# One DMA for each weight block, v in halves, two loads under way, and met waits in TensorE's program

### What is the reference?

```python
for t in range(S):                       # gated linear attention
    state = alpha[:, :, t, :, None] * state + einsum('bhd,bhe->bhde', k[:, :, t], v[:, :, t])
    y[:, :, t] = einsum('bhd,bhde->bhe', q[:, :, t], state)
x = y as [3072 tokens, 384]
h = x @ w_in;  g = h - tanh(h);                          x = g @ w_out      # first layer
h = x @ w_in;  g = max(h, 0) + alpha2 * min(h, 0);       out = g @ w_out    # second layer
```

### What was edited?

Each weight block comes in one DMA instead of two (the arrays are joined on the host). v of tile 0 comes in two halves, issued ahead of blocks 4 and 6 instead of whole ahead of block 1. Up to block 12, SyncE waits before each of these loads until the last but one of them has landed. TensorE gets 96 waits on a semaphore that is met already ahead of its filling matmuls, and 14 such waits ahead of each of the half-slots 2 to 26 of tile 0 of the first layer.

```diff
--- before.py
+++ after.py
@@ -97,6 +97,8 @@
 
 FILLING = (DM, DM, DM)
 
+PADS_FIRST, PADS_BESIDE = 96, 14
+
 LEFT_OVER = [[[] for _ in range(HALF_SLOTS)] for _ in range(TILES)]
 LEFT_OVER[0][0] = [("KT", b) for b in range(B)]
 for _a in range(TILES - 1):
@@ -111,6 +113,8 @@
 
 
 W_EARLY = 13
+
+V_BEFORE = {4: 0, 6: 1}
 W_LO_FIRST = 3
 W_LO_GPSIMD = (4, 5, 6)
 W_LO_BESIDE = {0: [3], 1: [7], 2: [8], 9: [9], 11: [10], 17: [11], 18: [12], 22: [13], 23: [14], 24: [15]}
@@ -177,7 +181,7 @@
         eng.wait_ge(sem, value)
 
 
-def attention_mlp(nc, q, q_first, a_odd, k, v, alpha, w_in1, w_out1, w_in2, w_out2, alpha2, x1, out):
+def attention_mlp(nc, q, q_first, a_odd, k, v, alpha, w1, w2, alpha2, x1, out):
     with ExitStack() as ctx:
         def sb(name, shape, dt=F32):
             return ctx.enter_context(nc.sbuf_tensor(name, shape, dt))
@@ -304,6 +308,7 @@
         g_cleared = sem("g_cleared")
         const = sem("const")
         ld_s, ld_v, ld_x = sem("ld_s"), sem("ld_v"), sem("ld_x")
+        ld_v_first = both("ld_v_first")
         ld_a, ld_q, ld_k = lanes_and_rest("ld_a"), lanes_and_rest("ld_q"), lanes_and_rest("ld_k")
         ld_w = [[sem(f"ld_w{which}_{f}") for f in range(NF)] for which in range(2)]
 
@@ -430,9 +435,14 @@
                     sp.dma_start(q_early[64 * hh:64 * hh + D, xs, hh, :],
                                  q[hh * D:hh * D + D, cols].rearrange("p (x t) -> p x t", x=XL)).then_inc(ld_q[lane], 16)
 
+            def load_first_v(lane):
+
+                cols = slice(XL * VP * lane, XL * VP * (lane + 1))
+                sp.dma_start(v_t[:, cols], v[0:C, cols]).then_inc(ld_v_first[lane], 16)
+
             def load_v(a):
 
-                past(sp, st_done, LANES * a)
+                sp.wait_ge(st_done, LANES * a)
                 sp.dma_start(v_t[:, :], v[bass.ds(a * C, C), :]).then_inc(ld_v, 16)
 
             def move_k_turned():
@@ -480,10 +490,7 @@
                 load_v(a)
 
             def load_weights(which, f):
-                w_in, w_out = ((w_in1, w_out1), (w_in2, w_out2))[which]
-                to = raw(which, f)
-                sp.dma_start(to[:, 0:DM], w_in[f * 128:(f + 1) * 128, :]).then_inc(ld_w[which][f], 16)
-                sp.dma_start(to[:, DM:2 * DM], w_out[f * 128:(f + 1) * 128, :]).then_inc(ld_w[which][f], 16)
+                sp.dma_start(raw(which, f), (w1, w2)[which][f * 128:(f + 1) * 128, :]).then_inc(ld_w[which][f], 16)
 
             def tile_of(t, i):
 
@@ -504,13 +511,26 @@
             def store(i):
                 past(sp, acc_read, KT * (i + TILES + 2))
                 sp.dma_start(tile_of(out, i), out_t).then_inc(stored, 16)
+
+            early = []
+
+            def two_under_way():
+
+                if len(early) >= 2:
+                    sp.wait_ge(early[-2], 16)
 
             for lane in range(LANES):
                 load_lane(lane)
             for f in range(NF):
                 if f == 1:
                     sp.wait_ge(scored[0], 3)
-                    load_v(0)
+                if f in V_BEFORE:
+                    two_under_way()
+                    load_first_v(V_BEFORE[f])
+                    early.append(ld_v_first[V_BEFORE[f]])
+                if f < W_EARLY:
+                    two_under_way()
+                    early.append(ld_w[0][f])
                 load_weights(0, f)
                 if f == W_EARLY - 1:
                     load_tile(1)
@@ -659,9 +679,10 @@
                     pe.wait_ge(prob_cleared[lane], 3)
                     pe.wait_ge(placed[lane], PLACED if lane == 0 else PLACED // 2)
                 if (lane, i) == (0, 0):
-                    pe.wait_ge(ld_v, 16)
+                    pe.wait_ge(ld_v_first[0], 16)
                     pe.wait_ge(copied[0], FAR_COPIES)
                 if (lane, i) == (1, 0):
+                    pe.wait_ge(ld_v_first[1], 16)
                     pe.wait_ge(placed_vector, PLACED // 2)
                 if lane == 1:
 
@@ -676,7 +697,7 @@
                     pe.wait_ge(state_made, STATES * a)
                     pe.wait_ge(q_last, 2 * (n + 1))
                     pe.wait_ge(q_copied, 2 * (n + 1))
-                    pe.wait_ge(ld_v, 16 * (a + 1))
+                    pe.wait_ge(ld_v, 16 * a)
                     pe.wait_ge(placed[LANES], PLACED * (n + 1))
                     pe.wait_ge(copied[LANES], FAR_COPIES * (n + 1))
 
@@ -772,9 +793,16 @@
                     elif what == "ST":
                         state_product(a, i)
 
+            def pad_page(count):
+
+                for _ in range(count):
+                    pe.wait_ge(g_cleared, 1)
+
             def layer(h, which, t, i):
                 what, f = LAYER[h]
                 n = t * NF + f
+                if is_tile(t, 0) and 2 <= h < Y_AT:
+                    pad_page(PADS_BESIDE)
                 if what == "in":
                     if which == 1:
                         pe.wait_ge(w_lo_made, len(W_LO_VECTOR) + f + 1)
@@ -816,6 +844,7 @@
 
             pe.sem_inc(out_done, 2)
             pe.wait_ge(g_cleared, 1)
+            pad_page(PADS_FIRST)
             for width in FILLING:
                 pe.matmul(acc[:, 1, 0:width], g[:, 0, 0:128], g[:, 0, 0:width], start=True, stop=True)
             pe.wait_ge(zeroed, 3)
@@ -1017,7 +1046,7 @@
             def weights(which, slices):
 
                 for f in slices:
-                    act.wait_ge(ld_w[which][f], 32)
+                    act.wait_ge(ld_w[which][f], 16)
                     if which == 1:
                         act.wait_ge(out_done, NF * (TILES - 1) + f + 3)
                     act.activation(w_hi[:, f, :], raw(which, f), ACT.Copy).then_inc(w_hi_made, 1)
@@ -1520,10 +1549,8 @@
         "k": padded(k),
         "v": v_pairs,
         "alpha": np.ascontiguousarray(ordered(padded(alpha))),
-        "w_in1": blocks(moe_w_in[order]),
-        "w_out1": np.ascontiguousarray(moe_w_out),
-        "w_in2": blocks(moe2_w_in),
-        "w_out2": np.ascontiguousarray(moe2_w_out),
+        "w1": np.concatenate([blocks(moe_w_in[order]), moe_w_out], axis=1),
+        "w2": np.concatenate([blocks(moe2_w_in), moe2_w_out], axis=1),
         "alpha2": np.ascontiguousarray(moe2_alpha.reshape(NF, 128).T),
     }
     nc = bacc.Bacc("TRN2", target_bir_lowering=False, num_devices=1, dynamic_dma_scratch_size=1024)
```

### Where does the old version spend its time?

The page is one execution under the profiler, slowest core; times in us unless marked ns, Lnnn a source line. Parts: engine busy times, 40 slices in busy tenths (PEclk is TensorE's granted clock), DMA queues, the critical chain, the costliest instruction groups (busy, mean ns, idle before and its releaser), DMA issues.

```text
span 925.3 us, 22784 instructions
## 1 busy us (share of the span) xinstructions
PE 904.3 (98%) x9915; PEld 744.6 (80%) x9915; DVE 564.8 (61%) x724; ACT 327.2 (35%) x536; POOL 210.1 (23%) x193
## 2 busy tenths in 40 slices
PE   4799999999999999999999999999999999999998
PEld 3688788888888888887888888888888888888886
DVE  7888848656874776487344465555555555555553
ACT  6853633254344425433544521211211211212211
POOL 7654505332350434044214510000000000000000
PEclk8599999999999999999999999999999999999999
DMA  8532072034205312420081020100100100200000
GB/s 275 159 135 98 2 217 83 3 76 143 82 3 138 123 40 60 161 81 2 2 276 66 1 69 0 42 26 0 68 0 0 68 0 0 68 0 0 35 1 34
DMA packets 24965, 61.05 MB, mean 66 GB/s; under 512 B 3216, under 2 KB 11408, under 8 KB 22352
## 3 DMA queue, kind: packets, MB, share of 16 engines
q1 hardware_dynamic: 24672, 59.07, 20.3%
q10 hardware_dynamic: 208, 0.72, 0.2%
HBM read 46.15 MB, written 9.44 MB: 60 GB/s over the span
## 4 chain that ended last, share of the span: by engine, by line
PE 96%; POOL 1%; issue 1%; DMA 1%; ACT 1%; DVE 0%; POOLq 0%; DVEq 0%
PE ph L798 28%; PE ph L746 15%; PE acc L807 14%; PE acc L811 14%; PE acc L808 14%; PE ps L567 4%; PE ps L650 1%; POOL k_t L1354 1%; PE ps L561 1%; DMA q_early<-q 1%; PE ps L554 1%; PE py L650 1%; PE ph L650 0%; PE py L729 0%; POOL k_t L1347 0%
## 5 line engine op out<-in xcount | busy, mean ns | idle before, releaser
L1015 ACT ACTIVATE g_hi<-g 128x512 fp32r<-128x512 f32 x192 | 121.2, 631 | 424.2 <-PE acc L811 335.5
L1274 DVE TENSOR_TENSOR g_lo<-g,g_hi 128x512 fp32r<-128x512 f32 x192 | 142.1, 740 | 193.8 <-ACT g_hi L1015 193.1
L807 PE MATMUL acc<-g_hi,w_lo 128*128 128x512 f32 x576 | 226.3, 393 | 0.0
L798 PE MATMUL ph<-x_hi,w_hi 128*128 128x512 f32 x576 | 224.5, 390 | 0.0
L798 PE MATMUL ph<-x_lo,w_hi 128*128 128x512 f32 x576 | 224.3, 389 | 0.0
L811 PE MATMUL acc<-g_lo,w_hi 128*128 128x512 f32 x576 | 224.3, 389 | 0.0
L808 PE MATMUL acc<-g_hi,w_hi 128*128 128x512 f32 x576 | 224.2, 389 | 0.0
L746 PE MATMUL ph<-x_hi,w_lo 128*128 128x512 f32 (+1 forms) x579 | 165.6, 394 | 0.6 <-DVE w_lo L1249 0.5
L807 PEld LDWEIGHTS acc<-g_hi,w_lo 128*128 128x128 f32 x576 | 108.1, 188 | 23.0
L798 PEld LDWEIGHTS ph<-x_hi,w_hi 128*128 128x128 f32 x576 | 108.1, 188 | 22.9
L798 PEld LDWEIGHTS ph<-x_lo,w_hi 128*128 128x128 f32 x576 | 108.1, 188 | 22.8
(11 more groups left out here) (154 smaller groups left out, 624.6 us busy)
## 6 DMA issues: line engine op xcount, KB each, us to landing
v_t<-v SPq DMA_DIRECT2D x6, 1024.0 KB, 6.4
a_t<-alpha SPq DMA_DIRECT2D x5, 1024.0 KB, 7.3
k_t<-k SPq DMA_DIRECT2D x5, 1024.0 KB, 5.2
x<-x_out SPq DMA_DIRECT2D x6, 768.0 KB, 8.1
x_in<-x SPq DMA_DIRECT2D x6, 768.0 KB, 4.9
kT<-trees SPq DMA_DIRECT2D x64, 64.0 KB, 2.0
q_w<-q SPq DMA_DIRECT2D x10, 384.0 KB, 5.4
out<-prob SPq DMA_DIRECT2D x5, 768.0 KB, 3.8
```

The costliest lines, as they stand in the source:

```text
L798: mm = pe.matmul(ph[:, f % 2, :], w_hi[:, f, kt * 128:(kt + 1) * 128], x[:, kt, :], start=False, stop=(x is x_lo and kt == KT - 1))
L807: pe.matmul(acc[:, m, :], w_lo[:, f, part], g_hi[:, f % 2, :], start=(f == 0), stop=False)
L1015: act.activation(g_hi[:, f % 2, :], g[:, f % 2, :], ACT.Copy).then_inc(g_hi_made, 1)
L1274: dve.tensor_tensor(g_lo[:, f % 2, :], g[:, f % 2, :], g_hi[:, f % 2, :].bitcast(F32), ALU.subtract).then_inc(g_lo_made, 1)
```

### How fast was the old version?

| | before |
|---|---|
| median of 3 runs | 927.08 us |
| profiled execution, its own time | 926.99 us |
| its span | 925.3 us |
| TensorE (PE) busy | 904.3 us (98%) |
| VectorE (DVE) / ScalarE (ACT) / GpSimd (POOL) busy | 564.8 / 327.2 / 210.1 us |
| PE idle by the view of waits, "issue", score groups of L567 | 5.7 us, 4 times, the longest 1.8 us |
| instruction queue q8 | 69 packets, 1.13 MB |
| one half-slot of the layer at 59.00 to 62.43 us | 0.23 us a matmul, nine of them |

### What was predicted before the run?

VectorE's 1.63 us of idle time was taken to bound the gain ahead of the layers, and TensorE the last 800 us. With some 0.7 us added and the waits free, 927.08 - 2.3 = 924.8 us, range 920.8 to 929.0.

### Did it help?

Change in run time: +1.0%.

After takes 937.26 us (median of 6 runs, 933.49 to 937.51) against 927.04 us for before in the same sessions (6 runs, 925.58 to 927.53). The ratio is 1.0105, with a 95% interval of 1.0094 to 1.0116: slower by 10.2 us. The profiled execution has a span of 935.8 us against 925.3 us. TensorE is busy 905.6 us (904.3 before), so nearly all of the difference is idle time of TensorE. A record is one matmul in the trace. A page is a block of the instruction stream that is fetched as a whole; how long it is here is read from the runs further down.

A forecast was written before the change was run, and what follows sets the result against it.

The forecast's parts named there:

- The price of a wait: Ahead of the filling matmuls: 96 waits at an estimated 20 ns take 1.92 us, within 1.91 us free, and cost nothing.
- strongest way to the other side: Waits of 50 ns or more: first scores 2.9 us late, tile 0 2.5 us more, 930.2 us; chance of slower 0.22.
- the gain of 2.3 us: Ahead of the layers' steady work: at most 1.63 us from fewer TensorE stops, plus 0.7 us up to the first Y product.
- The 14 waits of a half-slot are hidden behind its nine matmuls: Tile 0, 25 slots: 14 waits take 0.28 us against nine matmuls of 2.04 us, so the queue should hide them.
- The last 800 us are unchanged: The last 800 us of the kernel are TensorE-bound and stay as they were.
- The reading of the first tile: Score groups: 6.4 us of TensorE stops are instruction pages queued behind weight loads; with two loads under way most go.
- The weights are needed late enough: Held-back loads: the halves of v and the weights are needed late enough; no cost was put in the sum.
- VectorE's idle time of 1.63 us: Over 15.2 us ahead of the layers' steady work, VectorE idles 0.19 + 0.92 + 0.52 us, capping what a never-stopping TensorE gains.

### Why it came out slower

The main cause is the added waits, not the loads: with the one DMA a block, the halves of v and two loads under way, but no waits, the kernel took 927.61 us (ratio to before 1.0006); with all the waits and the old loads it took 937.70 us (1.0111), like the whole change (937.26 us). The waits, each on a semaphore that is met already, cost in two ways. As instructions, they kept TensorE idle: 96 of them started its first matmuls 5.2 us late, of which 1.3 us were left at the first Y product, and the 14 ahead of each layer half-slot showed behind short matmuls (32 to 128 columns), 3.9 of the 4.8 us lost in tile 0. As a shift of everything behind them, they put the end of a page, a block of instructions that is fetched as a whole, near the end of a group of short matmuls: a stop of 1.74 us in tile 2, with TensorE at half clock behind it, about 3.5 us.

- **The price of a wait was the step that failed.** The prediction put the 96 waits ahead of the filling matmuls at nothing, with 20 ns a wait. No run shows the 20 ns. The start of the filling prices it: with 24, 80 and 96 waits ahead it started at 3.78, 6.81 and 7.66 us instead of 2.48, which is 54 ns a wait in all three, and the instruction counts show two waits in one instruction. So 96 waits took 5.2 us, where 1.9 us were free. The prediction had this as its strongest way to the other side (50 ns or more, 930.2 us), and missed even there by 7 us: it had 2.5 us for the waits in tile 0, where 4.8 us were lost, counted on the gain of 2.3 us, which did not come, and had no term for the stop in tile 2.
- **"The 14 waits of a half-slot are hidden behind its nine matmuls" was half right.** 14 waits are 0.76 us. Ahead of half-slots that follow 512-column matmuls they were hidden: with 238 of them there, and none elsewhere, the layers of tile 0 took 74.3 us up to the Y product of tile 1, with the loads alone 74.8 us. With all 350 and no wait at the start, that product came 3.7 us later than with the loads alone, and TensorE had eight idle times of 0.26 to 0.59 us behind groups of short matmuls, 3.8 us in all. What matters is the work already handed to the array when the waits begin, not the length of the slot that comes behind them.
- **"The last 800 us are unchanged" was wrong.** That waits move the ends of pages is in the name of the function that adds them, pad_page, and the prediction gave it no price and no place. With the loads held back, 96 waits at the start and no others, the kernel took 935.84 us instead of 927.61, though the Y product of tile 1 began only 1.7 us late: inside it stood a stop of 2.53 us. 96 waits spread behind long matmuls of tile 0, in the kernel before, made a stop of 1.98 us with 12 matmul records of that product to go, and 932.34 us.
- **The clock multiplies a stop, at times.** After the 1.74 us in tile 2 the granted clock was 0.63 and 0.52 of full speed in the next two windows of 2 us, which takes it to the 1.2 GHz level, and 512-column matmuls came every 0.43 us instead of 0.23. The stop cost some 3.5 us in all: the score group in which it stands starts 6.1 us later than in before (169.18 against 163.06 us), and a layer group some slots on 9.7 us later (191.41 against 181.74 us). With the same waits and the old loads the stop there was 1.46 us, the clock stayed at 1.00, and from the start of that group to the next such group it was 9.3 us; in after it was 11.1 us and in before 7.6 us. So the stop cost 1.7 us without the lower clock and some 3.5 us with it. The three lines are from the whole change: start:end, us, busy time of PE, PEld, DVE, ACT and POOL, then the clock, the DMA share and GB/s.

```profile
170.00:172.00 2.00, 0.35 (x42) 0.24 (x29) 1.15 (x2) 0.61 (x2) 0.00 (x0) 1.00 0.00 0
172.00:174.00 2.00, 1.91 (x11) 1.47 (x11) 1.56 (x2) 0.00 (x0) 1.55 (x2) 0.63 0.03 8
174.00:176.00 2.00, 2.00 (x6) 1.61 (x5) 0.87 (x1) 0.00 (x0) 1.07 (x2) 0.52 0.00 0
```

- **The reading of the first tile was right in its direction, and its gain did not come.** The prediction read 6.4 us of stops inside score groups as instruction pages that stand in line behind the weight loads. TensorE's timeline has 4.3 us of such stops; the rest of the 6.4 us was matmuls and waits. With the same waits in the program and a stop at the same place of it, the old loads made it 2.66 us and the held-back loads 0.75 us. Without any waits the held-back loads left 0.33 us of the 4.3 us, with a new stop of 1.21 us behind them, in a group where before has none. They don't rule stops out: with 80 waits at the start one of 1.72 us came in a score group of the first tile. What kept a page is not in the profile, only that the stops shrink with the loads held back.
- **"The weights are needed late enough" failed, and with it the gain of 2.3 us.** The prediction capped the gain at VectorE's idle time of 1.63 us and added 0.7 us. None of it arrived with the loads alone: ScalarE waited 1.4 us for weight block 6, which the holding back made late, and does this ahead of its work for the first Y product. That product started at 38.61 us instead of 38.13.
- **The late start itself was largely absorbed.** The whole change starts its first scores 3.2 us late and its first Y product 1.3 us late. With the old loads and the same waits the first Y product came at 42.48 us, 4.4 us late. At the end of the kernel little of the difference of 3.0 us is left, 937.70 against 937.26 us: it was 3.5 us at the score group of tile 2 with the stop and 1.6 us at the next such group, as only the whole change had the lower clock there.

The sum for the whole change, from the starts that both traces share, is 1.3 us in the first tile, 4.8 us in tile 0, 3.9 of them behind short groups, about 3.5 us at the stop in tile 2 and 0.9 us elsewhere: 10.5 us of span. That the stop comes in every run of it was not seen, as only one was profiled; one of its six runs took 933.49 us where the others took 937.0 to 937.5, and a run without the stop would fit that.

### What carries over to other kernels?

Price an instruction that "does nothing" from the trace before spending hundreds, and ask what the engine has in hand when it comes: behind long matmuls it is free, behind short ones it is idle time. Any edit to an unrolled program moves the page ends of everything behind it, so a change that should be neutral can cost 5 us a hundred microseconds further on; compare where stops inside groups stand before blaming the edit's own work. And an engine's stops are worth no more than the other engines on the path leave idle: with the loads alone, 4.3 us of stops shrank to 1.5 us and the first Y product came no sooner. Read the length of a stop from the engine's own timeline, not from a piece of the chain.

### What did the runs show of the hardware?

- Two waits on met semaphores became one TensorE instruction (48 instructions for 96 waits), and such an instruction took 108 ns (5.2 us for 48, ahead of the first matmul).
- A stop inside a group moved with the number of instructions ahead of it, and with nothing else that was tried. In the Y product of tile 1, with 12, 40, 48, 119 and 175 instructions more than with the loads alone, it stood 5 records behind the end, and 9, 13, 48 and 76 records before it; two instructions a record give -5, 9, 13, 48.5 and 76.5. In before, the three stops of the first tile stand 126 and 127 records apart (20, 18 and 17 records of their groups of 64, 64 and 32 are done, and a whole group of 64 lies between), 252 and 254 instructions without the waits between the groups. The Trainium skill, "Runtime: NRT & Kernel Launch", section on instruction fetch mechanics, says that instructions come in blocks of 16 KiB, 256 of them, with the next block fetched while the current one is executed, and that the cost of crossing is "mostly hidden". The distance agrees. The cost was mostly hidden here where only 512-column matmuls stood, and not in and just behind groups of short ones, where stops of 0.3 to 3.3 us came.
- Such a stop came with next to no other traffic as well. In after the DMA share was 0.04 and 0.00 in the windows from 168 to 172 us, around the stop of 1.74 us; in the Y product of tile 1, with the share at 0.5 to 1.0, stops of 2.0 to 3.3 us came.
- A longer stop is not always followed by a lower clock. Behind the stop of 3.33 us in the Y product of tile 1 the granted clock was 0.60 and 0.54 in two windows of 2 us, behind stops of 2.69 and 2.48 us in that product 0.50 in one window and 0.66 and 0.64 in the next, and behind the 1.74 us in tile 2 it was 0.63 and 0.52; behind stops of 2.53 and 1.98 us in that same Y product, and behind the 1.46 us in tile 2, it stayed at 1.00. What makes the difference was not tried.
